# Reordering the matmuls of two products inside a half step: from runs of six and twelve to one by one

**Trace summary.** How to read it: one execution, slowest core, us unless ns; L and a number is a source line. 1 busy time by engine, 2 the same in 40 slices (tenths; PEclk the granted TensorE clock), 3 DMA queues, 4 the chain that set the end, 5 groups by cost and what they waited for, 6 DMA issues and landing times.

```text
span 1955.9 us, 34169 instructions
## 1 busy us (share of the span) xinstructions
PE 1928.5 (99%) x12829; PEld 1851.3 (95%) x12829; DVE 1400.8 (72%) x2733; ACT 801.6 (41%) x1520; POOL 0.8 (0%) x7
## 2 busy tenths in 40 slices
PE   6999999999999999999999999999999999999999
PEld 6999999999888889888889999999999999999999
DVE  6545554456788878887767777777777777777777
ACT  4333343344444444444434434443443444344342
POOL 0000000000000000000000000000000000000000
PEclk9999999999999999999999999999999999999999
DMA  5211120046877777777897877777788777777775
GB/s 184 66 56 59 39 87 1 37 157 249 311 283 292 309 309 309 297 292 299 313 374 240 288 254 234 267 249 229 269 310 308 259 251 243 257 246 251 253 243 178
DMA packets 133571, 447.63 MB, mean 229 GB/s; under 512 B 12448, under 2 KB 12448, under 8 KB 125216
## 3 DMA queue, kind: packets, MB, share of 16 engines
q1 hardware_dynamic: 133408, 445.45, 63.6%
HBM read 306.73 MB, written 138.67 MB: 228 GB/s over the span
## 4 chain that ended last, share of the span: by engine, by line
PE 92%; DVE 3%; DMA 2%; issue 1%; ACT 1%; SPq 0%; DVEq 0%; ACTq 0%
PE ps L855 34%; PE ps L1013 24%; PE ps L891 13%; PE ps L745 10%; PE ps L763 9%; DMA w_block<-blocks_out 2%; PE ps L705 1%; PE ps L684 1%; PE ps L691 0%; PE ps L783 0%; DVE relu L1662 0%; DVE stage L1579 0%; DMA raw_up<-in_w 0%; ACT stage L1173 0%; DMA attention<-in_k 0%
## 5 line engine op out<-in xcount | busy, mean ns | idle before, releaser
L1013 PE MATMUL ps<-w_stages,h 128*128 128x256 f32 x4032 | 549.9, 281 | 1.1 <-DVE x_or_acc L1890 1.1
L1013 PEld LDWEIGHTS ps<-w_stages,h 128*128 128x128 f32 x4032 | 533.2, 189 | 1.2 <-DVE h L1821 1.2
L1890 DVE SCALAR_TENSOR_TENSOR x_or_acc<-ps,gate,x_or_acc 128x256 f32<-128x256 f32 x648 | 299.7, 481 | 31.6 <-PE ps L1013 31.6
L855 PE MATMUL ps<-xe,w_block 128*128 128x384 f32 x1512 | 304.7, 336 | 0.0
L855 PEld LDWEIGHTS ps<-xe,w_block 128*128 128x128 f32 x1512 | 254.3, 189 | 0.3 <-DVE u_and_c L1848 0.3
L891 PE MATMUL ps<-w_dn_pairs,hid_hi 128*128 128x512 f32 x768 | 240.4, 394 | 0.4 <-issue 0.3
L855 PE MATMUL ps<-xf,w_block 128*128 128x384 f32 x1134 | 228.4, 336 | 3.6 <-DMA w_block<-blocks_out 3.6
L855 PEld LDWEIGHTS ps<-xf,w_block 128*128 128x128 f32 x1134 | 190.0, 188 | 4.9 <-issue 4.8
L1821 DVE TENSOR_TENSOR h<-s,h 128x384 fp32r<-128x384 f32 x256 | 141.6, 553 | 73.1 <-ACT h L1301 73.1
L891 PEld LDWEIGHTS ps<-w_dn_pairs,hid_hi 128*128 128x128 f32 x768 | 141.0, 188 | 19.5 <-issue 1.1
L855 PE MATMUL ps<-xe,w_pair 128*128 128x384 f32 x792 | 155.2, 336 | 2.6 <-DVE u_or_c L1765 1.9
(11 more groups left out here) (159 smaller groups left out, 2507.0 us busy)
## 6 DMA issues: line engine op xcount, KB each, us to landing
w_stages<-stages_out SPq DMA_DIRECT2D x96, 1024.0 KB, 6.8
w_block<-blocks_out SPq DMA_DIRECT2D x126, 512.0 KB, 3.7
blocks_out<-w_pair SPq DMA_DIRECT2D x32, 1792.0 KB, 7.3
w_block<-blocks_out SPq DMA_DIRECT2D x189, 256.0 KB, 5.7
stages_out<-turned_parts SPq DMA_DIRECT2D x30, 1024.0 KB, 5.1
stages_out<-w_dn_pairs SPq DMA_DIRECT2D x32, 768.0 KB, 5.3
raw_up<-in_w SPq DMA_DIRECT2D x32, 512.0 KB, 3.7
raw_dn<-in_w SPq DMA_DIRECT2D x32, 512.0 KB, 3.6
```

The costliest lines, as they stand in the source:

```text
L855: last = nc.tensor.matmul(bank, weights[:, c * P:(c + 1) * P], x_of(idx)[:, x, c * TILE:(c + 1) * TILE], start=(begins and c == 0 and m == ...
L1013: last = nc.tensor.matmul(ps[:, at, 0:HALF], h[(2 * n + r) % RINGS][:, j, x, tokens], w_stage(j)[:, r, w, :], start=(j in (S1, A11, A12) a ...
L1890: nc.vector.scalar_tensor_tensor(out=dst, in0=ps[:, at, 0:HALF], scalar=scale, in1=dst, op0=ALU.mult, op1=ALU.add).then_inc(stage_taken, 1)
```

**Timings so far.**

- time, median of 3: 1959.79 us (1958.58 to 1964.42)
- profiled execution: time, span: 1957.88 us, 1955.9 us
- granted TensorE clock, mean: 0.997
- busy in 1200 to 1400 us: PE, weight load, VectorE, ScalarE: 200.00, 200.00, 153.86, 81.00 us
- same stretch: matmuls, granted clock, DMA share: 1423, 1.00, 0.73
- PE waits for `w_block` loads, 1000 to 1900 us: 3.6 us in 3 waits, longest 1.9
- `ps` 256-column matmuls (L1013), mean of one: 281 ns
- `ps` 384-column matmuls (L855, `w_block`), mean of one: 336 ns

**Task.**

```python
h = np.maximum(x @ w_in, 0.0); x = (s * h * h + b) @ w_out          # dense layer
P = np.exp(x @ w_gate - max)                                        # then 8 rounds of normalising
for e in range(E):                                                  # 8 experts, F = 1024
    h = np.maximum(x @ w1[e], 0.0)
    out += P[:, e:e + 1] * (h @ w2[e])
```

**Change tried.** The six matmuls of a block product and those of the sums of the same half step are issued in turn: one 384-column matmul, then one 256-column matmul (first half of a step) or two (second half), six times. The waits of the sums stand behind the first matmul of the product, those of the product ahead of it. Number, shapes and operands of the matmuls and the order within each accumulation are the same; the first tile's `period` calls the same `product` as before.

```diff
-            def product(g, idx, bank, begins, ends):
+            def product_ready(g, idx):
...
+            def product_step(g, idx, bank, begins, ends, step):
+
+                n = g - FIRST
+                c, (w, x) = step // 3, ((0, 0), (0, 1), (1, 0))[step % 3]
                 held = w_block if n > 0 else w_pair[(RESIDENT if n == 0 else g) % RINGS]
...
+                last = nc.tensor.matmul(
+                    bank, held[:, WEIGHT_OF[idx], w, c * P:(c + 1) * P], x_of(idx)[:, x, c * TILE:(c + 1) * TILE],
+                    start=(begins and step == 0), stop=(ends and step == 5), skip_group_check=True)
+                if step == 5:
+                    last.then_inc(product_done, 1)
...
+            def stage_sums_step(n, j, b, step):
+
+                r, (x, w) = step // 3, ((0, 0), (0, 1), (1, 0))[step % 3]
+                at = 2 + b if j in X_STAGES else 2 + TC + b
+                last = nc.tensor.matmul(ps[:, at, 0:HALF], h[(2 * n + r) % RINGS][:, j, x, b * P:(b + 1) * P],
+                                        w_stage(j)[:, r, w, :],
+                                        start=(j in (S1, A11, A12) and step == 0), stop=(step == 5),
+                                        skip_group_check=True)
+                if step == 5:
+                    last.then_inc(stage_done, 1)
 
             def both_streamed(step):
 
                 n, j = divmod(step - STAGE_LAG, PRODUCTS)
                 for half in range(2):
                     q = 2 * step + half
-                    if q < 2 * ALL_PAIRS * PRODUCTS:
-                        streamed(*divmod(q, PRODUCTS))
+                    runs = q < 2 * ALL_PAIRS * PRODUCTS
+                    if runs:
+                        streamed_ready(*divmod(q, PRODUCTS))
+                    for at in range(6):
+                        if runs:
+                            streamed_step(*divmod(q, PRODUCTS), at)
+                        for third in ((0,), (1, 2))[half]:
+                            if n >= 0 and at == 0:
+                                stage_sums_ready(n, j, third)
+                            if n >= 0:
+                                stage_sums_step(n, j, third, at)
                     if q < SUMS:
                         sums(FIRST - 1, q)
-                    if n >= 0 and half == 0:
-                        stage_sums(n, j, 0)
-                    if n >= 0 and half == 1:
-                        stage_sums(n, j, 1)
-                        stage_sums(n, j, 2)
```

More of the change, by code:

```diff
@@ L850, in product @@
                     pe.wait_ge(block_loaded[next(m for m, group in enumerate(BLOCK_LOADS) if idx in group)], 16 * n)
+            def product_step(g, idx, bank, begins, ends, step):
+                n = g - FIRST
+                c, (w, x) = step // 3, ((0, 0), (0, 1), (1, 0))[step % 3]
                 held = w_block if n > 0 else w_pair[(RESIDENT if n == 0 else g) % RINGS]
[L852 to L859, removed]
+                last = nc.tensor.matmul(
[3 more added lines that the diff above has]
+                    last.then_inc(product_done, 1)
+            def product(g, idx, bank, begins, ends):
+                product_ready(g, idx)
+                for step in range(6):
+                    product_step(g, idx, bank, begins, ends, step)
             def sums(g, n):
@@ L966, in period, with streamed_ready @@
                 small_at_end(g)
-            def streamed(n, idx):
+            def streamed_ready(n, idx):
                 g = FIRST + n
-                a, bb = at_bank(g)
                 if idx == 0:
                     pe.wait_ge(c11_made, g)
-                    product(g, 0, a, True, False)
                 if idx == 1:
@@ L979, in streamed, with streamed_step, stage_sums_ready @@
                         pe.wait_ge(a12_made, n)
-                    product(g, 1, bb, True, False)
                 if idx == 2:
                     pe.wait_ge(p1_made, g + 1)
-                    product(g, 2, a, False, False)
                 if idx == 3:
                     pe.wait_ge(p7_made, g + 1)
-                    product(g, 3, bb, False, True)
                 if idx == 4:
                     pe.wait_ge(u2_made, g + 1)
-                    product(g, 4, a, False, False)
                 if idx == 5:
                     pe.wait_ge(c21_made, g + 1)
-                    product(g, 5, bb, True, True)
                 if idx == 6:
                     pe.wait_ge(c22_made, g + 1)
-                    product(g, 6, a, False, True)
-            def stage_sums(n, j, b):
+                product_ready(g, idx)
+            def streamed_step(n, idx, step):
+                a, bb = at_bank(FIRST + n)
+                bank = bb if idx in (1, 3, 5) else a
+                product_step(FIRST + n, idx, bank, idx in (0, 1, 5), idx in (3, 5, 6), step)
+            def stage_sums_ready(n, j, b):
                 if b == 0:
@@ L1002, in stage_sums @@
                 if j in X_STAGES:
-                    at, before = 2 + b, {A11: (n - 1, A22), S2: (n, A11), S3: (n, S2), A22: (n, S3)}[j]
+                    before = {A11: (n - 1, A22), S2: (n, A11), S3: (n, S2), A22: (n, S3)}[j]
                 else:
-                    at, before = 2 + TC + b, {S1: (n - 1, A12), S4: (n, S1), A12: (n, S4)}[j]
+                    before = {S1: (n - 1, A12), S4: (n, S1), A12: (n, S4)}[j]
                 if before[0] < 0:
```

**Outcome.** New time over old: 1.0033, so close to no change.

| | before | changed |
|---|---|---|
| time, median of 20 launches | 1959.87 us (1957.02 to 1964.42) | 1966.66 us (1962.29 to 1970.95) |
| ratio to before, 95% interval | | 1.0033 (1.0024 to 1.0041) |
| profiled execution: time, span | 1957.88, 1955.9 us | 1964.66, 1962.6 us |

The account below looks back on a forecast made before the run. The prediction took TensorE's back-to-back matmul chain to bound the streamed tiles, with VectorE partly idle. It counted 0 for the pace and +1 us for block-load waits, 1961 us in all, with cases at 1946 and 1973 us.

Parts of the forecast that it names:

- the two other cases that it named: Whole kernel: 1946 us if the weight load averages out; 1973 us if VectorE reaches the takes of A11 late; no chances given.
- The sum: Whole kernel: 0 for the order of the matmuls and +1 us for block loads, giving 1961 us.
- The pace: Mixed steps: some 14 us lost on 256-column matmuls, recoverable only if loads ran further ahead; counted 0.
- The opposite case that the prediction named: 256-column matmuls in 216 mixed steps: mixing averages out the weight load, some 3.6 ns each, 1946 us; no chance given.
- The waits: Products end at their half step's end; block loads requested up to 1.4 us later, waits of 3.6 us may grow; +1 us.
- the tightest place: Takes of A11 after the half step's end: add, s1 and two takes need about 1.8 us, have about 2.
- The 0.4 us stall in 32 rounds: Takes of A11: VectorE arrives late and TensorE waits, 13 us in all, 1973 us; strongest way to be slower, no chance given.
- The same reasoning: Streamed steps: a product ends at its half step's end, leaving its reader 1.75 or 2.47 us, not 3.18; that fits.

**Why the prediction was right, and where its sum was not.**

The change issues the matmuls of a half step (six of 384 columns for a block product, six or twelve of 256 columns for sums) in turn and not in runs. The forecast was 1961 us, hardly any change; the time of 1966.66 us lies between the two other cases that it named, 1946 and 1973 us. The kernel is 6.5 us slower, ratio 1.0033 (1.0024 to 1.0041), for two causes: the order itself costs 13 ns in each of 216 steps, 2.9 us, and the end of the kernel cost some 3 us in the profiled launch, mainly because the last product ends too late for VectorE (1.2 us) and the clock fell behind the longer wait (1.5 us). The sum had neither. It had 1 us, for a wait that grew by 0.3 us; that the time still fell between the two cases is owed to the distance between them.

**The pace was counted as 0; it is 2.9 us, the largest single part.** The prediction saw that the weight load of a matmul starts with the matmul ahead of it and never earlier, and inferred that a 256-column matmul hides one load wherever it stands, so order would not matter. The first half is right: in the changed kernel a load still starts with the matmul ahead. The inference is wrong: the same matmuls, with no wait between them, take 4241 ns a step in turn and 4228 ns in runs. The twelve of 384 columns rose from 2091 to 2128 ns, the eighteen of 256 columns fell from 2137 to 2113 ns. With the mixing in all steps but the last, and the end of the kernel as before, the kernel was 1.0017 (1.0005 to 1.0030) times as long, with the same means of one as in the changed kernel, 279 and 339 ns, and its mixed steps took 3.1 us more than before.

What in the order costs the 13 ns is not shown. The nearest account is that what a short predecessor leaves unfinished of a load is paid by the matmul behind it: a 384-column matmul behind a 256-column one takes 174 to 182 ns, behind another 384-column one mostly 173 to 175, and in the changed kernel all twelve of a step stand behind a 256-column one, before two. Three readings do not fit it:

- Before, one of these two takes 178 ns and the other 175, no more than the third of the same run, which stands behind a 384-column one.
- With the matmuls mixed in pairs, six of twelve stand behind a 256-column one and the step takes 4241 ns all the same; the half step with the most sums loses nothing (2471 ns for 2472), the other 13 ns.
- In the first expert tile of the kernel before, runs of six 384-column matmuls follow 512-column ones. The first takes 172 ns, but the second 179 and the others 173, some 1043 ns in all, hardly less than the 1044 and 1047 ns of the runs behind 256-column ones.

So a price for each turn from one product's bank and weights to the other's, or for both accumulations being open at once, stands as a rival. A fixed price for each turn does not fit alone: the pairs have half the turns of the changed kernel and lose as much. Why the 256-column ones gain behind single 384-column ones and not behind pairs stays open too.

The opposite case that the prediction named, loads averaging out for 1946 us (14 us less, 65 ns a step), came in part: the 256-column matmuls did recover 24 ns of a step. The 384-column ones took 37.

**The waits were counted as +1 us, of block loads; the block loads grew by 0.3 us, and the end of the kernel, which the sum did not have, by some 3.** The prediction's argument in the stretch held. It looked at the tightest place: VectorE must take the sums called A11 out of their banks before the sums of the next step reuse these, and it gave that about 1.8 us of work and about 2 us of room. The changed kernel's timeline:

```profile
1505.18 0.56 DVE L1877 TENSOR_TENSOR p_and_a<-ps,p_and_a 128x384 f32<-128x384 f32 x1 [0.94 <-PE ps L857]
...
1505.65 0.55 DVE L1884 SCALAR_TENSOR_TENSOR s<-u_and_c,p_and_a 128x384 f32<-128x384 f32 x1
...
1506.12 0.87 DVE L1912 TENSOR_SCALAR x_or_acc<-ps,gate 128x256 f32<-128x256 f32 x2
...
1507.08 0.40 PE L1022 MATMUL ps<-w_stages,h 128*128 128x256 f32 x2
```

The add, the operation behind it (s1) and the two takes run from 1505.18 to 1506.99, 1.8 us. The takes end at 1506.59 and 1506.99, and the matmuls that reuse their banks start at 1507.08 and 1507.20, so the room is 0.2 us at the tighter one. The 0.4 us stall in 32 rounds, 1973 us, did not come.

The same reasoning (a product now ends at its half step's end) was not carried to the last half step that has a product. Behind it comes the drain, eight steps of sums alone, with no product under which VectorE could catch up. There VectorE's takes begin 1.2 us later against the end of the mixed stretch, TensorE's wait behind them grows from 1.05 to 1.95 us, and two short gaps ahead of it add 0.3 us. With that one step put back in runs the wait was 1.27 us and the kernel 1.0018 (1.0007 to 1.0029) times as long, not 1.0033; with that one step alone mixed the wait was 2.22 us. Two more pieces hang on the end: 0.6 us because the last two groups of sums finish together and leave VectorE two takes (it went when the drain was put back in runs), and in the profiled launch 1.5 us because the clock fell to half behind the longer wait. Pace 2.9, late takes 1.2, last takes 0.6, clock 1.5 and block loads 0.3 make 6.5 of the 6.7 us between the profiled spans; the other 0.2 us lie ahead of the first mixed step.

The clock's part differs from launch to launch. With a wait of 2.22 us it fell in one profiled kernel (last step alone mixed) and not in another (drain back in runs), so how much of the median it explains is not settled. The mean granted clock was 0.9954 over the 20 launches of the changed kernel and 0.9957 over 35 later launches of the kernel before; that difference is worth an estimated 0.6 us (0.0003 of 1960 us), so the 1.5 us belong to the profiled launch and not to every one.

**What to carry to other kernels.**

The order of long and short matmuls is not neutral even where nothing waits: here it cost 13 ns in 4228. Compare a whole round from start to start for each order, not single places: by the places behind a short matmul alone, mixing in pairs should have cost 5 ns and cost the full 13. Interleaving two accumulation groups also makes both end late; follow that to the last round, where nothing is left to hide it, and put the last round back in the order in which its slowest reader is served first. A stretch that is 99% busy before and after can still have lost time: compare start to start, not busy sums.

**What the runs showed of the hardware that was not expected.**

- The pace of a matmul depends on its place in the order by some nanoseconds, and the median over some 200 rounds repeats from kernel to kernel of the same order to about a nanosecond: 182 ns at one place of the half step, 176 at another, for the same shape.
- A load of 128 columns of weights lasts 188 ns in the trace, while 256-column matmuls with a load each follow one another in 117 to 121 ns: a matmul starts with 74 ns of its own load still to run. The Trainium skill, "TensorE: Matmul & The Clock Gate", section "LDWEIGHTS (loading the stationary operand)", gives columns divided by 1.2, an estimated 107 ns; the measured 188 ns decides here.
- Under 2 us of idle TensorE (1.95 us) was followed by 0.50 of the clock, 1.2 GHz, which cost 1.5 us over the 90 matmuls behind it. So was a wait of 2.22 us with the last step alone mixed; 2.22 us with the drain put back in runs were not, nor were waits of 1.05 and 1.27 us.
